# Low parts of x and of the last experts' h on VectorE, and a GpSimd queue without landing waits, in the second of two MoEs

**Trace summary.** One profiled execution on the slowest core, in us unless ns is written; L12 is line 12 of the kernel. 1 busy time (PEld: TensorE's weight loads), 2 busy tenths in 40 slices (PEclk: granted clock), 3 DMA queues, 4 the chain that ended last, 5 costly groups with the idle time before them and its releaser, 6 DMA issues.

```text
span 1164.2 us, 22885 instructions
## 1 busy us (share of the span) xinstructions
PE 1009.2 (87%) x7189; PEld 864.7 (74%) x7190; DVE 498.5 (43%) x1513; ACT 456.4 (39%) x1030; POOL 490.0 (42%) x455
## 2 busy tenths in 40 slices
PE   5999999996189999989999984359999999998796
PEld 4889888995178888868888863248777787787685
DVE  3776767766712111141111145855646556440000
ACT  4767677672222222242222240114333343334441
POOL 6444454440041000040000040327786777877882
PEclk9999999998589999999999996559999999989998
DMA  7555555541441111123111100423232532325300
GB/s 206 151 131 153 149 144 145 134 128 34 153 173 36 40 41 36 36 104 109 40 36 36 36 31 15 145 100 101 100 110 95 188 103 107 109 93 188 109 28 28
DMA packets 57404, 113.57 MB, mean 98 GB/s; under 512 B 6672, under 2 KB 23056, under 8 KB 57360
## 3 DMA queue, kind: packets, MB, share of 16 engines
q1 hardware_dynamic: 51280, 92.98, 25.9%
q0 software_dynamic: 6080, 19.98, 5.4%
HBM read 91.37 MB, written 21.57 MB: 97 GB/s over the span
## 4 chain that ended last, share of the span: by engine, by line
PE 46%; POOL 15%; issue 14%; DVE 8%; DMA 8%; DVEq 4%; ACT 4%; POOLq 1%; SPq 0%; ACTq 0%
DMA out<-sb_rows_out,sb_tokens_at 6%; POOL sb_w2l L537 5%; PE ps_bank L806 5%; POOL sb_hl L600 4%; PE ps_bank L788 4%; PE ps_bank L807 4%; PE ps_bank L808 4%; PE ps_bank L790 4%; PE ps_bank L789 4%; PE ps_bank L691 3%; PE ps_bank L680 3%; PE ps_bank L708 2%; PE ps_bank L726 2%; PE ps_bank L710 2%; DVEq L1189 2%
## 5 line engine op out<-in xcount | busy, mean ns | idle before, releaser
L526 POOL COPY sb_gather_at<-sb_slot_token_i 128x1 int32 (+1 forms) x28 | 6.0, 215 | 326.8 <-PE ps_bank L767 275.3
L1432 DVE TENSOR_TENSOR sb_hl<-ps_bank,sb_hh 128x512 fp32r<-128x512 f32 x52 | 35.7, 686 | 232.1 <-ACT sb_hh L1060 232.1
L995 ACT ACTIVATE sb_probs<-sb_masked,sb_neg_max 128x260 f32<-128x260 f32 (+1 forms) x192 | 94.3, 491 | 66.6 <-DVE sb_neg_max L1176 60.7
L537 POOL TENSOR_TENSOR sb_w2l<-sb_w_raw,sb_w2h 128x1024 fp32r<-128x1024 f32 x44 | 107.7, 2456 | 19.3 <-ACT sb_w2h L1046 13.9
L502 POOL TENSOR_TENSOR sb_kl<-sb_k_raw,sb_kh 128x768 fp32r<-128x768 f32 x32 | 58.6, 1830 | 126.8 <-ACT sb_kh L1008 126.6
L936 PE MATMUL ps_bank<-sb_xh,sb_w1h 128*128 128x384 f32 x256 | 96.7, 378 | 9.2 <-ACT sb_h L1115 8.2
L589 POOL TENSOR_TENSOR sb_w1l<-sb_w_raw,sb_w1h 128x1024 fp32r<-128x1024 f32 x32 | 75.7, 2383 | 39.8 <-ACT sb_w1h L1041 39.6
L788 PE MATMUL ps_bank<-sb_w1h,sb_xh 128*128 128x512 f32 x208 | 84.2, 405 | 8.0 <-DVE sb_w1l L1421 6.2
L1176 DVE CUSTOM_DVE_ANT_0 sb_masked<-ps_bank,sb_mask 128x260 f32<-128x260 f32 (+1 forms) x192 | 75.8, 401 | 35.3 <-PE ps_bank L680 31.3
L806 PE MATMUL ps_bank<-sb_w2h,sb_hh 128*128 128x512 f32 x208 | 86.3, 415 | 3.9 <-POOL sb_w2l L537 0.3
L938 PE MATMUL ps_bank<-sb_xh,sb_w1l 128*128 128x384 f32 x256 | 88.6, 346 | 0.0
(11 more groups left out here) (296 smaller groups left out, 2701.5 us busy)
## 6 DMA issues: line engine op xcount, KB each, us to landing
sb_w_raw<-w1b SPq DMA_DIRECT2D x8, 2048.0 KB, 8.6
sb_w_raw<-w2b SPq DMA_DIRECT2D x8, 2048.0 KB, 9.1
sb_q_raw<-qT SPq DMA_DIRECT2D x64, 192.0 KB, 3.5
sb_k_raw<-kT SPq DMA_DIRECT2D x64, 192.0 KB, 3.6
y_rows<-sb_y_out SPq DMA_DIRECT2D x34, 258.0 KB, 2.5
sb_v<-v_tiles SPq DMA_DIRECT2D x32, 192.0 KB
x_rows<-sb_x_pair SPq DMA_DIRECT2D x16, 384.0 KB, 3.6
sb_w_raw<-w1a SPq DMA_DIRECT2D x3, 2048.0 KB, 7.8
```

The source lines that it names most:

```text
L537: pool.tensor_tensor(w2_part(w2l, p), w2_part(raw2, p), w2_part(w2h, p).bitcast(F32), ALU.subtract).then_inc(w2_lo[m], 1)
L995: act.activation(probs[g % 2][:, 0:width(g)], masked_scores[g % 2][:, 0:width(g)], ACT.Exp, bias=neg_max[g % 2][:], scale=-1.0, accum_out= ...
```

**Timings so far.**

| | before |
|---|---|
| time, median of 3 runs (lowest, highest) | 1174.85 us (1174.46, 1175.33) |
| the profiled execution's own time, and its span | 1165.96 us, 1164.2 us |
| mean granted TensorE clock | 0.931 |
| share of the span, TensorE / VectorE / ScalarE / GpSimd | 87% / 43% / 39% / 42% |
| TensorE busy, 883 to 932 us (an expert with routing) | 47.67 of 49 us |
| GpSimd busy, the same stretch | 37.02 of 49 us |
| TensorE busy, 1079 to 1122 us (no routing) | 35.09 of 43 us |
| TensorE busy, 1122 to 1164 us (last expert and end) | 29.82 of 42 us |
| GpSimd, one low h (128x384) / one quarter of low w2 | 1.02 / 2.38 us |
| GpSimd, wait for a landed scatter, 1030 to 1165 us | 16.4 us in 7 waits |

**Computes.**

```python
def _moe2_ref(x, w_gate, w1, w2):
    N, D, E, F = 3072, 512, 8, 1024
    cap = N // E
    logits = x @ w_gate
    order = np.argsort(-logits.flatten())
    for idx in order:
        tok, e = (int(idx) // E, int(idx) % E)
        if assigned[tok] >= 0 or counts[e] >= cap:
            continue
        assigned[tok] = e
        counts[e] += 1
    for e in range(E):
        mask = assigned == e
        h = np.maximum(x[mask] @ w1[e], 0.0)
        out[mask] = h @ w2[e]
```

**Modification.** The low part of x is made by VectorE, from the transposed rows in PSUM, and ScalarE no longer keeps a float32 copy of them. The same is done for the low part of h in the experts E - 2 and E - 1 (`FREE = E - 2`); in the experts before, low h stays on GpSimd. GpSimd does not wait for stored rows: ScalarE waits on the DMA's own semaphores, one for each output buffer. The indirect DMAs take their offsets from `slots2_i` and from a `tokens_at` that has room for all experts, without copies. The gather of the next expert is put ahead of the last low h in GpSimd's queue; where low h isn't on GpSimd it stands behind the fourth quarter of low w2. The places of the next expert's transposes change (they were 8, 13 and 18 of the 24 places of the down product), and the loops over experts are unrolled for ScalarE and GpSimd.

```diff
--- before.py
+++ after.py
@@ -154,9 +154,9 @@
         rows_in = sb("rows_in", [P, CT, ROW])
         x32 = sb("x32", [P, DM])
         h32 = [sb(f"h32_{i}", [P, NB]) for i in range(2)]
+        FREE = E - 2
         rows_out = [sb(f"rows_out{i}", [P, DM]) for i in range(2)]
-        slots_at = sb("slots_at", [P, CT], I32)
-        tokens_at = [sb(f"tokens_at{i}", [P, CT], I32) for i in range(2)]
+        tokens_at = sb("tokens_at", [P, E, CT], I32)
         mine = sb("mine", [P, MT], BF16)
         mine_run = sb("mine_run", [P, MT], BF16)
         over1 = sb("over1", [P, MT])
...
@@ -297,8 +296,7 @@
         h2_hi, h2_lo = sem("h2_hi"), sem("h2_lo")
         y2_ready = sem("y2_ready")
         y2_copied = sem("y2_copied")
-        out_stored = sem("out_stored")
-        scattered = sem("scattered")
+        out_stored = [sem("out_stored_even"), sem("out_stored_odd")]
 
         block = ctx.enter_context(nc.Block())
 
@@ -428,7 +426,8 @@
                 settle(sp)
                 ex = sp.value_load(expert_ki[0:1, bass.ds(k, 1)], min_val=0, max_val=E - 1)
                 load_weights(1, k, w1b[ex], w2b[ex])
-            sp.wait_ge(out_stored, 16 * NT)
+            for stored in out_stored:
+                sp.wait_ge(stored, 16 * (NT // 2))
 
 
         @block.gpsimd
@@ -557,99 +556,70 @@
             pool.wait_ge(y_stored, tiles * 16 + 16)
             settle(pool)
 
-            credit(x2_lo, 1)
             credit(h2_lo, 2)
-            credit(scattered, 2)
-
-            def gather(k, a):
+
+            def gather(k):
 
                 pool.wait_ge(phase_done, k + 1)
-
                 pool.wait_ge(xp2_ready, k * CT + 1)
-                settle(pool)
-                pool.tensor_copy(slots_at[:], slots2_i[:, bass.ds(k, 1)].rearrange("p a c -> p (a c)")
-                                 ).then_inc(slots_copied, 1)
-                pool.wait_ge(slots_copied, k + 1)
                 settle(pool)
                 for i in range(CT):
                     pool.indirect_dma_start(out=rows_in[:, i], out_offset=None, in_=y_dram,
-                                            in_offset=bass.IndirectOffsetOnAxis(ap=slots_at[:, i:i + 1], axis=0)
+                                            in_offset=bass.IndirectOffsetOnAxis(ap=slots2_i[:, k, i:i + 1], axis=0)
                                             ).then_inc(gathered2, 16)
 
-            def keep_tokens(k, a):
+            def keep_tokens(k):
 
                 pool.wait_ge(gathered2, k * 16 * CT + 16 * CT)
-                if not (isinstance(k, int) and k == 0):
-                    pool.wait_ge(scattered, k * CT - CT + 2)
                 settle(pool)
-                pool.tensor_copy(tokens_at[a][:], rows_in[:, :, DM].bitcast(I32)).then_inc(tokens_kept, 1)
+                pool.tensor_copy(tokens_at[:, k], rows_in[:, :, DM].bitcast(I32)).then_inc(tokens_kept, 1)
 
             def low_w1(k, p):
                 pool.wait_ge(w1_hi[1], k * WP + p + 1)
                 pool.tensor_tensor(w1_part(w1l, p), w1_part(raw1, p), w1_part(w1h, p).bitcast(F32), ALU.subtract
                                    ).then_inc(w1_lo[1], 1)
 
-            def low_x(k, i):
-                pool.wait_ge(x2_hi, k * CT + i + 2)
-                cols = slice(i * P, (i + 1) * P)
-                pool.tensor_tensor(xl[:, :, cols], x32[:].rearrange("p (c n) -> p c n", c=DC),
-                                   xh[:, :, cols].bitcast(F32), ALU.subtract).then_inc(x2_lo, 1)
-
             def low_h(k, f):
                 pool.wait_ge(h2_hi, k * FC + f + 3)
                 pool.tensor_tensor(hl[:, f], h32[f % 2][:], hh[:, f].bitcast(F32), ALU.subtract).then_inc(h2_lo, 1)
 
-            def scatter(k, a, i):
-
+            def scatter(k, i):
+
+                at = (k * CT + i) % 2
                 pool.wait_ge(y2_copied, k * CT + i + 3)
                 settle(pool)
                 pool.indirect_dma_start(
-                    out=out, out_offset=bass.IndirectOffsetOnAxis(ap=tokens_at[a][:, i:i + 1], axis=0),
-                    in_=rows_out[(a + i) % 2][:], in_offset=None).then_inc(out_stored, 16)
-
-            def landed(k, i):
-                pool.wait_ge(out_stored, (k * CT + i) * 16 + 16)
-                settle(pool)
-                pool.memset(spare_pool[:, i:i + 1], 0.0).then_inc(scattered, 1)
+                    out=out, out_offset=bass.IndirectOffsetOnAxis(ap=tokens_at[:, k, i:i + 1], axis=0),
+                    in_=rows_out[at][:], in_offset=None).then_inc(out_stored[at], 16)
 
             for p in range(WP):
                 low_w1(0, p)
-            gather(0, 0)
-            keep_tokens(0, 0)
-            for i in range(CT):
-                low_x(0, i)
-
-            def expert(k, a, last):
+            gather(0)
+            keep_tokens(0)
+
+            def expert(k, last):
 
                 for f in range(FC):
-                    low_h(k, f)
+                    if f == FC - 1 and not last:
+                        gather(k + 1)
+                    if k < FREE:
+                        low_h(k, f)
                     if f < WP:
                         low_w2(1, k, f)
 
                 if not last:
-                    gather(k + 1, 1 - a)
                     low_w1(k + 1, 0)
                     low_w1(k + 1, 1)
-                    keep_tokens(k + 1, 1 - a)
+                    keep_tokens(k + 1)
                     low_w1(k + 1, 2)
-                scatter(k, a, 0)
+                scatter(k, 0)
                 if not last:
-                    low_x(k + 1, 0)
                     low_w1(k + 1, 3)
-                    low_x(k + 1, 1)
-                landed(k, 0)
-                scatter(k, a, 1)
-                if not last:
-                    low_x(k + 1, 2)
-                landed(k, 1)
-                scatter(k, a, 2)
-                landed(k, 2)
-
-            with pool.Fori(0, E // 2 - 1) as kk:
-                for a in range(2):
-                    expert(kk * 2 + a, a, False)
-            expert(E - 2, 0, False)
-            expert(E - 1, 1, True)
+                scatter(k, 1)
+                scatter(k, 2)
+
+            for k in range(E):
+                expert(k, k == E - 1)
 
 
         @block.tensor
@@ -901,12 +871,15 @@
 
                 pe.wait_ge(gathered2, k * 16 * CT + 16 * CT)
                 if i < 2:
-                    pe.wait_ge(h2_hi, k * FC + 2)
+                    if isinstance(k, int) and k > FREE:
+                        pe.wait_ge(h2_lo, k * FC + 2)
+                    else:
+                        pe.wait_ge(h2_hi, k * FC + 2)
                 else:
-                    pe.wait_ge(x2_hi, k * CT + i)
+                    pe.wait_ge(x2_lo, k * CT + 1)
                 transpose_rows(h2_ps[i % 2], rows_in[:, i], xp2_ready)
 
-            def expert_products(k, a, routing, last):
+            def expert_products(k, a, routing, turns):
                 def route_at(place):
 
                     if routing:
@@ -923,10 +896,13 @@
                             put_slots(E - 1)
 
 
-                pe.wait_ge(x2_lo, k * CT + CT + 1)
+                pe.wait_ge(x2_lo, k * CT + CT)
                 for f in range(FC):
 
-                    pe.wait_ge(h2_hi, k * FC + f + 1)
+                    if isinstance(k, int) and k >= FREE:
+                        pe.wait_ge(h2_lo, k * FC + f + 1)
+                    else:
+                        pe.wait_ge(h2_hi, k * FC + f + 1)
                     hp = h2_ps[f % 2][:, 0:NB]
                     cols = slice(f * P, (f + 1) * P)
                     for c in range(DC):
@@ -955,8 +931,9 @@
                         if f == FC - 1:
                             mm.then_inc(y2_ready, 1)
                         route_at(DC * FC + i * FC + f)
-                        if not last and (i, f) in ((1, 0), (1, 5), (2, 2)):
-                            transpose_in(k + 1, ((1, 0), (1, 5), (2, 2)).index((i, f)))
+                        for turn, place in enumerate(turns):
+                            if place == i * FC + f:
+                                transpose_in(k + 1, turn)
 
             for step in range(STEPS):
                 if step != PUT:
@@ -965,18 +942,19 @@
                     credit(xp2_ready, 1)
             for step in range(STEPS):
 
-                if step == STEPS - 4:
+                if step == STEPS - 2:
                     transpose_in(0, 0)
-                if step >= STEPS - 2:
-                    transpose_in(0, step - (STEPS - 3))
+                    transpose_in(0, 1)
+                if step == STEPS - 1:
+                    transpose_in(0, 2)
                 route(1, step)
             with pe.Fori(0, E // 2 - 2) as kk:
                 for a in range(2):
-                    expert_products(kk * 2 + a, a, True, False)
-            expert_products(E - 4, 0, True, False)
-            expert_products(E - 3, 1, False, False)
-            expert_products(E - 2, 0, False, False)
-            expert_products(E - 1, 1, False, True)
```

(97 more changed lines are left out.)

**After the run.** Faster: a run takes 0.96% less time than it did.

| | before | after |
|---|---|---|
| time, median (lowest, highest) | 1174.85 us (1171.82, 1176.04), 5 runs | 1162.67 us (1159.48, 1165.55), 5 runs |
| ratio, with its 95% interval | | 0.9904 (0.9878 to 0.9931) |
| the profiled execution's own time | 1165.96 us | 1162.53 us |
| span, mean granted TensorE clock | 1164.2 us, 0.931 | 1160.8 us, 0.925 |
| GpSimd / ScalarE / VectorE busy | 490.0 / 456.4 / 498.5 us | 440.9 / 439.0 / 522.2 us |

The change makes the kernel 12.2 us faster at the median, 1.0% by the ratio. The two profiled executions are only 3.4 us apart, because the one of the kernel before was 9 us under its own median. Over all its timed executions in this study the kernel before spread from 1164.5 to 1181.1 us, and its mean clock fell as its time rose (0.931 at 1164.5 us, 0.914 at 1180.7 us).

What follows compares the result with a forecast made beforehand. TensorE, busy 47.7 of 49 us in routing experts, leaves gains in the last three: 18.4 us together, less 2.5 us of routing delay and about 1 us at expert 0, net 15 us, to 1160 us (1154 to 1167).

Steps and rivals of the forecast that it cites:

- to expert 0, from the first count of the second routing turn: Start of the second MoE's experts: expert 0 was to start about 1 us later.
- experts 0 to 4: Experts with routing: 0.7 us later choice for each of five, less a small wait for GpSimd's low x, 2.5 us lost.
- expert E - 3: Low h stays on GpSimd, which starts about 4 us sooner; gather earlier; less the earlier transposes, 4.5 us gained.
- expert E - 2: About 5.6 us of up products gained, plus 4.0 us of gather waiting and 2.8 us of half clock.
- expert E - 1: Last expert: 1.5 us of TensorE's waits for h were to go.
- the wait for h: Last three experts: TensorE's 8.2 us wait, laid to GpSimd needing 3.4 us against about 2.0 us of products a block.
- the last gather was to land in time: Expert E-2: gather issued right behind the fourth low w2, saving 4.0 us of waiting and 2.8 us of half clock.
- VectorE's third low x: Experts with routing: it was to delay the next routing choice, 0.7 us for each of five experts.

**Why the prediction was right in sum, and wrong in several of its terms.**

The prediction was 1160 us, 15 us less; measured are 1162.67 us, 12.2 us less. Main cause of the gain: in the last three experts TensorE no longer waits for h (8.2 us in 7 waits before, none after). They took 129.8 us before and 117.7 us after in the first pair of profiles, and 128.1 against 118.7 us in a pair whose first routing steps stand at later places, so 9 to 12 us. Two parts of the change share this about evenly. With low h of the last two experts put back on GpSimd the three experts took 124.2 us and the kernel 1168.64 us, 6 us more than with it on VectorE; the rest of the change had brought the other 5.6 us. Where each acts is seen when an expert's up product (first product to the first of the down product) is set apart from what follows it, in us:

| | before | low h of the last two back on GpSimd | after |
|---|---|---|---|
| up product of E - 3, E - 2, E - 1 | 23.4, 21.8, 18.7 | 17.8, 17.5, 17.5 | 17.8, 16.7, 16.7 |
| rest of E - 3, E - 2 | 24.5, 24.8 | 26.9, 28.0 | 27.1, 23.0 |

Of the 12.9 us that the up products lose, 11.2 go with low h still on GpSimd. There GpSimd starts its turn sooner: in E - 2 its first low h began 7.7 us behind TensorE's first product before, and begins 3.3 us behind it in the kernel with low h back. Before, it had first waited for two stored blocks to land:

```profile
1075.20 0.10 POOL L613 MEMSET sb_spare_pool<- 128x1 f32 x1 [4.55 <-DMA out<-sb_rows_out,sb_tokens_at]
1078.91 0.09 POOL L613 MEMSET sb_spare_pool<- 128x1 f32 x1 [1.89 <-DMA out<-sb_rows_out,sb_tokens_at]
1079.10 1.01 POOL L600 TENSOR_TENSOR sb_hl<-sb_h,sb_hh 128x384 fp32r<-128x384 f32 x1
```

No run put these waits back alone, so that they are what delayed GpSimd is read from the traces; low x, the other work taken off it, isn't needed for it (with low x of the experts 0 to 5 back on GpSimd, the up product of E - 3 stayed at 17.8 us). Low h on VectorE brings its part mostly in the down product of E - 2: the last gather is issued 13.4 us behind the expert's first product and not 19.8 us, and TensorE waits 3.7 us for it and not 7.5 us.

The table sets the terms against the traces; the third column is the pair in which both kernels had their first routing steps at later places, which takes out the waits for the routing choice and the half clock behind them, though not the wait at the jump in TensorE's loop.

| stretch | forecast | first pair of profiles | pair with later places |
|---|---|---|---|
| to expert 0, from the first count of the second routing turn | +1.0 us | -2.2 us | -2.0 us |
| experts 0 to 4 | +2.5 us | +13.1 us | +4.0 us |
| expert E - 3 | -4.5 us | -3.1 us | -3.2 us |
| expert E - 2 | -12.4 us | -6.9 us | -4.1 us |
| expert E - 1 | -1.5 us | -2.1 us | -2.1 us |
| from the last product to the end | 0 | -2.0 us | -2.0 us |

Ahead of that first count lie another 0.2 us of gain in the first pair and 1.6 us in the second, which nothing explains.

- Right in size, and for E - 2 with some luck in its cause: the wait for h. The prediction held that GpSimd can't keep up, with 3.4 us of low parts for a block of 2.0 us of products, and gave 5.6 us of expert E - 2 to low h on VectorE. On VectorE a low h of 128x384 takes 0.56 us, within the forecast of under 0.69 us, and the up product loses 5.1 us (21.8 to 16.7 us). But 4.3 of these 5.1 us are gone with low h still on GpSimd at the same 3.4 us a block (17.5 us): what had made TensorE wait was in the main how late GpSimd began. The prediction credits that sooner start to E - 3 alone, where it is right.
- Wrong: the last gather was to land in time, which was to give back 4.0 us of waiting and 2.8 us of half clock. TensorE still waits 3.7 us, and the half clock behind it, 7 us long before and 3.5 us after in the first pair, is 3.4 us before and 6.6 us after in the pair with later places. The gather is issued at once behind the fourth low w2, but that same operation frees the weight buffer, and the 2 MB load of w2 leaves SyncE in the same moment. The first and the third of the three gather instructions in the trace after (start, length), and the load:

```profile
1092.51 0.98 POOL L567 DMA_INDIRECT sb_rows_in<-y_rows,sb_slots_i  x1 [0.16 <-issue]
...
1095.06 0.95 POOL L567 DMA_INDIRECT sb_rows_in<-y_rows,sb_slots_i  x1 [0.30 <-issue]
```

```profile
1092.50 0.37 SPq L392 DMA_DIRECT2D sb_w_raw<-w2b  x1
```

  The landing takes 7.3 us at the median of the three, against 4.2 us before, where the load had left 4.9 us ahead of the first gather:

```profile
sb_rows_in<-y_rows,sb_slots_i POOLq DMA_INDIRECT x3, 7.3
```

```profile
sb_rows_in<-y_rows,sb_slots_at POOLq DMA_INDIRECT x3, 4.2
```

  With low h of the last two experts back on GpSimd the load left 3.0 us ahead, and the landing took 5.6 us. That the load slows the gather is read from these traces; no run held that load back.
- Too high: expert E - 3, -4.5 us. Its up product loses 5.7 us, but the wait for its gather grows from 4.0 to 5.6 us. The first transpose now stands at place 5 of the down product and not at 8, and the load of w2 leaves 3.0 us ahead of the gather and not 4.9 us, with a landing of 5.4 us against 4.4 us.
- Wrong in its mechanism: VectorE's third low x was to delay the next routing choice by 0.7 us an expert. With low x back on GpSimd the waits for the choice fell by 0.1 us each and the time stayed (1161.66 us). The 0.68 us subtraction mostly fills a gap that VectorE had between its small operations: from the scan ahead of it to the next operation behind it are 0.72 us, and 0.58 us without it. The wait did grow, from 1.4 to 1.8 us at the boundary to expert 4, but counted from VectorE's first operation behind the tie ranking the choice comes only 0.03 us later, and TensorE arrives 0.35 us sooner.
- Not forecast: 4.0 us at the boundary between experts 1 and 2, where TensorE's loop jumps back. They make most of the +4.0 us in the third column: expert 1 goes from 47.7 to 51.1 us there. In every profile of a kernel with the change in which the load of expert 3's w1 went out ahead of the jump, the wait is 3.7 to 4.0 us; in the kernel before the boundary shows 0.3 to 0.8 us. With that load held until behind the jump the wait fell to 0.8 us, and the time to 1157.59 us, which the spread doesn't tell apart from 1162.67 us. The Trainium skill, "Runtime: NRT & Kernel Launch", section "Instruction fetch mechanics", says that a taken branch whose target isn't in the window fetched ahead costs a DMA fetch before execution goes on; the one instruction packet that moves at 878 us, between TensorE's last product at 877.4 us and the next at 881.35 us, agrees. Why the packet comes later in the changed kernel, with the load in full flow beside it, isn't shown.
- Not forecast: the half clock at the boundaries. The changed kernel and three variants of it with the original places of the routing steps (low x back on GpSimd, low h back, the w1 load held) had the clock at 1.2 GHz for a while behind all four boundaries, twelve of the sixteen with waits of 1.5 to 1.8 us. The kernel before, whose waits there are 0.6 to 1.4 us, had it at one boundary in two executions of 1164.5 and 1166.0 us and at three in one of 1173.5 us. This is why a pair of profiles shows +13.1 us for experts 0 to 4 and the medians show nothing like it: with the waits removed, the kernel before gains 1.1% (ratio 0.9889) and the changed kernel 1.3% (ratio to the kernel before 0.9780, where it was 0.9904), the same within their intervals. The Trainium skill, "TensorE: Matmul & The Clock Gate", Part 1, says that the gate follows how busy TensorE has been recently, and that the number of slow matmuls at a kernel's start differs from run to run; that two executions of the kernel before with the same waits had half clock at one boundary and at three is of the same kind, though these boundaries lie far from the start.
- Missing terms, both small gains: expert 0 starts 2 us sooner, since the transposes of its rows no longer stand ahead of three routing steps and wait 1.7 us for the gather there; and the end comes 2 us sooner, since GpSimd no longer waits 1.9 us for its last store and clears a cell behind it.

The terms that were too high in the forecast (E - 2 and E - 3) and the 4.0 us at the jump are set off by the delay of the routing that didn't come and by the gains at the start and the end; that the sum came out within 3 us is in part luck. The prediction's range was sized for these terms, not for a kernel whose executions spread over 16 us.

**What to carry to other kernels.**

When two engines wait on the same last operation, moving it forward also moves what the other one starts: a gather put behind the operation that frees a weight buffer meets the load for which that buffer is freed. Before a stage table of two profiles is trusted, set each profiled execution's own time beside its kernel's median, and the granted clock of each stage beside its length. Where an engine meets a wait of even 1 to 2 us at every turn of a loop, filling it with work that is already there (here: products ahead of the first counts) was worth 13 to 15 us, more than the change itself. And before work is moved off an engine because it seems too slow for its rate, look at when the engine begins: here most of the wait for h went once GpSimd started its turn 4.4 us sooner.

**What the runs showed of the hardware.**

- TensorE's clock fell to 1.2 GHz behind waits of 1.1 us in one execution and not in another of the same kernel; behind waits of 1.5 to 1.8 us it fell in each of 12 cases, and behind three of four waits of 2.6 to 3.0 us it fell for a shorter time than behind those. Behind a wait of 4.0 us it fell for 3.4 us in one kernel and for 12 us in another. What sets the length wasn't settled.
- At the jump back in its loop, where one instruction packet moves, TensorE stood for 3.7 to 4.0 us with a 2 MB load beside it (the queue's share of the engines 101.4%), and for 0.8 us with the load held. The kernel before stood for 0.3 to 0.8 us although the load was out, with the packet ahead of its full flow.
- Three gathers of 128 rows landed the later, the closer behind a 2 MB load they were issued: medians of 7.3 us at the same moment, 5.4 and 5.6 us at 3.0 us behind it, 4.2 and 4.4 us at 4.9 us, and 3.7 us at 5.7 us. No run varied this alone.
- The span ends 6.5 us behind GpSimd's last instruction in both kernels (1157.69 to 1164.2 us before, 1154.30 to 1160.8 us after), so the landing wait that stood at the very end of GpSimd's queue was paid in full. Here are the last instructions of GpSimd, before and after:

```profile
1154.73 0.96 POOL L606 DMA_INDIRECT out<-sb_rows_out,sb_tokens_at  x1 [2.48 <-ACT sb_rows_out L1121]
1157.59 0.10 POOL L613 MEMSET sb_spare_pool<- 128x1 f32 x1 [1.89 <-DMA out<-sb_rows_out,sb_tokens_at]
```

```profile
1153.34 0.96 POOL L591 DMA_INDIRECT out<-sb_rows_out,sb_tokens_at  x1 [4.47 <-ACT sb_rows_out L1101]
```
